# Attention before two MLPs: PSUM banks divided three and three between scores and transpositions, and the first MLP tile's elementwise work one slot earlier

**Profile.** How to read it: one execution, slowest core, us unless ns; L and a number is a source line. 1 busy time by engine, 2 the same in 40 slices (tenths; PEclk the granted TensorE clock), 3 DMA queues, 4 the chain that set the end, 5 groups by cost and what they waited for, 6 DMA issues and landing times.

```text
span 661.9 us, 8747 instructions
## 1 busy us (share of the span) xinstructions
PE 637.5 (96%) x3230; PEld 527.5 (80%) x3230; DVE 401.7 (61%) x744; ACT 320.5 (48%) x581; POOL 188.6 (28%) x201
## 2 busy tenths in 40 slices
PE   9889998999999999999999999999999999999998
PEld 7767777877667888888888888888888888888886
DVE  4555555499999999998899885444432222232222
ACT  6556666565666777776777643222222222222222
POOL 8986881023342000000000247887400000000000
PEclk9899999999999999999999999999999999999999
DMA  6435533001111000000000013333000000010001
GB/s 196 118 125 152 157 109 96 17 17 47 48 34 48 1 1 0 2 0 1 0 1 2 16 49 99 93 96 95 1 32 33 0 1 1 0 65 0 1 0 65
DMA packets 27739, 30.08 MB, mean 45 GB/s; under 512 B 14640, under 2 KB 15152, under 8 KB 27696
## 3 DMA queue, kind: packets, MB, share of 16 engines
q1 hardware_dynamic: 27696, 29.52, 14.7%
HBM read 26.36 MB, written 3.15 MB: 45 GB/s over the span
## 4 chain that ended last, share of the span: by engine, by line
PE 85%; DVE 13%; issue 1%; ACT 0%
PE ps L537 34%; PE ps L577 20%; PE ps L555 15%; PE ps L480 6%; PE ps L435 4%; PE ps L456 4%; DVE g_lo L899 3%; DVE qs L833 2%; DVE pv L858 1%; DVE pv L843 1%; DVE qs L854 1%; DVE qs L851 1%; PE ps L418 1%; DVE pv L841 1%; PE ps L507 1%; DVE p_sb L823 1%
## 5 line engine op out<-in xcount | busy, mean ns | idle before, releaser
L537 PE MATMUL ps<-x_hi,wi_hi 128*128 128x512 f32 x384 | 150.0, 391 | 0.0
L537 PE MATMUL ps<-x_hi,wi_lo 128*128 128x512 f32 x384 | 150.0, 391 | 0.0
L537 PE MATMUL ps<-x_lo,wi_hi 128*128 128x512 f32 x384 | 149.4, 389 | 0.0
L924 DVE TENSOR_TENSOR g_lo<-pv,g_hi 128x512 fp32r<-128x512 f32 x48 | 35.3, 735 | 172.3 <-ACT g_hi L751 172.3
L555 PE MATMUL ps<-g_hi,wo 128*128 128x512 f32 x384 | 127.7, 393 | 6.1 <-DVE g_lo L899 6.1
L751 ACT ACTIVATE g_hi<-pv 128x512 fp32r<-128x512 f32 x48 | 30.4, 633 | 198.5 <-PE ps L577 190.7
L577 PE MATMUL ps<-wo,g_hi 128*128 128x512 f32 x384 | 126.0, 390 | 0.0
L555 PEld LDWEIGHTS ps<-g_hi,wo 128*128 128x128 f32 x384 | 72.1, 188 | 25.9 <-POOL wo L401 10.9
L537 PEld LDWEIGHTS ps<-x_lo,wi_hi 128*128 128x128 f32 x384 | 72.5, 189 | 15.3
L537 PEld LDWEIGHTS ps<-x_hi,wi_lo 128*128 128x128 f32 x384 | 72.1, 188 | 15.1
L577 PEld LDWEIGHTS ps<-wo,g_hi 128*128 128x128 f32 x384 | 72.1, 188 | 14.9
(11 more groups left out here) (80 smaller groups left out, 945.0 us busy)
## 6 DMA issues: line engine op xcount, KB each, us to landing
raw<-in_w_in_dram SPq DMA_DIRECT2D x32, 256.0 KB, 3.0
raw<-in_w_out_dram SPq DMA_DIRECT2D x32, 256.0 KB, 2.6
v_sb<-in_v_t_dram SPq DMA_DIRECT2D x12, 256.0 KB, 3.3
out_dram<-raw SPq DMA_DIRECT2D x12, 256.0 KB, 2.3
k_raw<-in_k_f_dram SPq DMA_DIRECT2D x11, 264.0 KB, 4.8
q_raw<-in_q_f_dram SPq DMA_DIRECT2D x11, 256.0 KB, 4.9
k_raw<-in_k_f_dram SPq DMA_DIRECT2D x2, 132.0 KB, 2.4
q_raw<-in_q_f_dram SPq DMA_DIRECT2D x2, 128.0 KB, 2.5
```

What stands on the lines that cost most here:

```text
L537: last = nc.tensor.matmul(ps[:, bank, :], wt[:, f, w], xt[:, d, t], start=(k == 0), stop=(k == 3 * KT - 1))
L924: nc.vector.tensor_tensor(g_lo[:, n % 2, :], pv[:, n % 2, :], fl(g_hi[:, n % 2, :]), ALU.subtract).then_inc(glo2_done, 1)
```

**Timings so far.**

- time before, median of 3 runs: 664.29 us (664.14 to 664.45)
- time of the profiled execution: 663.67 us
- its span in the profile: 661.9 us
- TensorE (PE) busy: 637.5 us, 96% of the span
- VectorE (DVE) busy: 401.7 us, 61%
- ScalarE (ACT) busy: 320.5 us, 48%
- GpSimd (POOL) busy: 188.6 us, 28%
- granted TensorE clock, mean: 0.997 of full speed
- share of PE in the chain that ended last: 85% (DVE 13%, issue 1%)

**Computes.**

```python
def _attn_ref(q, k, v, n_sink, window):
    scores = (1.0 / np.sqrt(D)) * np.matmul(q, k.transpose(0, 1, 3, 2))
    keep = is_sink | in_window          # pos_k < 4, or 0 <= pos_q - pos_k < 128
    scores = np.where(keep, scores, -1e9)
    a = np.exp(scores - np.max(scores, axis=-1, keepdims=True))
    a = a / (np.sum(a, axis=-1, keepdims=True) + 1e-09)
    return np.matmul(a, v)

def _moe_ref(x, w_in, w_out, a, b):
    h = x @ w_in
    P = a[0] + a[1] * h + a[2] * h**2 + a[3] * h**3
    Q = 1.0 + np.abs(b[0]) * np.abs(h) + np.abs(b[1]) * h**2
    return (P / (Q + 1e-6)) @ w_out

def _moe2_ref(x, w_in, w_out):
    h = np.maximum(x @ w_in, 0.0)
    return (h * h) @ w_out
```

**Change tried.** Scores now use the banks 5, 6 and 7, one bank for each head in turn, so that the scores of pair p wait until the first head of pair p-1 is masked (before: both heads of pair p-2). Transpositions use the banks 0, 1 and 4 in turn, and only 0 and 1 for the last ones of each kind; a table holds each one's bank and the one that had the bank before it, whose reading it waits for. ScalarE's `head(0)` and VectorE's `make_q(0)` and `make_p(0)` move from slot 51 to slot 50, and `finish_g(0)` from slot 52 to slot 51, ahead of the last two normalisations, which stand in slot 52; `invert(0)` stays in slot 51.

```diff
--- before.py
+++ after.py
@@ -118,8 +118,8 @@
         ps = ctx.enter_context(nc.psum_tensor("ps", [128, 8, 512], f32))
 
 
-        S_BANK, S_RING = 4, 2
-        T_BANK, T_RING = 0, 2
+        S_BANK, S_RING = 5, 3
+        T_BANKS, T_BANKS_LATE = (0, 1, 4), (0, 1)
         O_BANK, O_RING = 2, 2
 
         H_BANK, H_RING = 4, 4
@@ -244,10 +244,22 @@
             if g == 2 and i - 1 in FAR:
                 t_order.append(("s", FAR.index(i - 1)))
 
+        T_PLACE, T_LAST = {}, {}
+        turn = 0
+        for kind, k in t_order:
+            banks = T_BANKS if kind == "p" and k < PAIRS_ALL - 3 or kind == "x" and k < NB - 3 or kind == "s" and k < len(FAR) - 1 else T_BANKS_LATE
+            bank = banks[turn % len(banks)]
+            turn += 1
+            T_PLACE[kind, k] = bank, T_LAST.get(bank)
+            T_LAST[bank] = kind, k
+
         def t_place(kind, k):
 
-            n = t_order.index((kind, k))
-            return T_BANK + n % T_RING, t_order[n - T_RING] if n >= T_RING else None
+            return T_PLACE[kind, k]
+
+        def s_bank(h):
+
+            return S_BANK + h % S_RING
 
 
         @block.sync
@@ -426,24 +438,28 @@
                 if i > 0 and g == 0:
                     pe.wait_ge(k_split, i)
                     pe.wait_ge(q_split, i)
-                if p >= S_RING:
-                    pe.wait_ge(masked, 2 * (p - S_RING + 1))
+                if 2 * p + 1 >= S_RING:
+                    pe.wait_ge(masked, 2 * p + 2 - S_RING)
                 for n, (qq, kk) in enumerate(((q_hi, k_hi), (q_lo, k_hi), (q_hi, k_lo))):
                     for a in range(2):
                         rows = slice(D * a, D * (a + 1))
-                        bank = S_BANK + (2 * p + a) % (2 * S_RING)
+                        bank = s_bank(2 * p + a)
                         last = nc.tensor.matmul(ps[:, bank, 0:len(slots) * cols].rearrange("p (j k) -> p j k", k=cols),
                                                 qq[rows, i % QB, g, :], kk[rows, blocks, g, 0:cols], start=(n == 0), stop=(n == 2))
                 last.then_inc(scored, 1)
 
+            def t_read(kind, k):
+                if kind == "p":
+                    pe.wait_ge(pt_ready, k + 1)
+                elif kind == "s":
+                    pe.wait_ge(pst_ready, k + 1)
+                else:
+                    pe.wait_ge(xa_lo, k + 1)
+
             def t_bank(kind, k):
                 bank, before = t_place(kind, k)
-                if before and before[0] == "p":
-                    pe.wait_ge(pt_ready, before[1] + 1)
-                elif before and before[0] == "s":
-                    pe.wait_ge(pst_ready, before[1] + 1)
-                elif before:
-                    pe.wait_ge(xa_lo, before[1] + 1)
+                if before:
+                    t_read(*before)
                 return bank
 
             def turn_p(p):
@@ -517,7 +533,10 @@
                 if m == 0:
                     if n < H_RING:
                         pe.wait_ge(xa_lo, CH // BLK)
-                        pe.wait_ge(masked, 2 * (PAIRS_ALL - S_RING) + n + 1)
+                        if bank in T_BANKS:
+                            t_read(*T_LAST[bank])
+                        else:
+                            pe.wait_ge(masked, max(h for h in range(2 * PAIRS_ALL) if s_bank(h) == bank) + 1)
                     else:
                         pe.wait_ge(p2_done, n - H_RING + 1)
                     if f == 0 and c > 0:
@@ -676,6 +695,8 @@
                     copy_turned(s - 3)
                 if s < PAIRS_ALL:
                     exp_pair(s)
+                if s == PAIRS_ALL + 2:
+                    head(0)
                 if g == 0 and i - 1 in FAR:
 
                     k, own = FAR.index(i - 1), window(i - 1)[2]
@@ -704,7 +725,6 @@
                     act.wait_ge(coef_in, 32)
                     nc.scalar.activation(cf[:, 4:6], coef[:, 4:6], ACT.Abs).then_inc(cf_ready, 1)
                 if s == PAIRS_ALL + 3:
-                    head(0)
                     invert(0)
                 if s == PAIRS_ALL + 4:
                     head(1)
@@ -821,7 +841,7 @@
                 for a in range(2):
                     h = 2 * g + a
                     nc.vector.tensor_tensor_reduce(out=p_sb[:, i % PB, h].rearrange("p j k -> p (j k)")[:, 0:n],
-                                                   in0=ps[:, S_BANK + (2 * p + a) % (2 * S_RING), 0:n],
+                                                   in0=ps[:, s_bank(2 * p + a), 0:n],
                                                    in1=mask[:, kind].rearrange("p j k -> p (j k)")[:, 0:n], scale=-SCALE, scalar=3.0e38,
                                                    op0=ALU.add, op1=ALU.min, accum_out=nmax[:, i % PB, h:h + 1]).then_inc(masked, 1)
 
@@ -888,10 +908,10 @@
                 if s == 3 * PAIRS:
                     dve.wait_ge(coef_in, 32)
                     nc.vector.tensor_scalar(cf[:, 0:4], coef[:, 0:4], -1.0, None, ALU.mult).then_inc(cf_ready, 1)
-                if s == PAIRS_ALL + 3:
+                if s == PAIRS_ALL + 2:
                     make_q(0)
                     make_p(0)
-                if s == PAIRS_ALL + 4:
+                if s == PAIRS_ALL + 3:
                     finish_g(0)
 
             def split_g(n):
```

**Estimate beforehand.** TensorE was taken to bound attention; six removed waits (-9.2 us) and the cost of the moved elementwise work (+0.6 us) summed to -8.6 us, giving 655.7 us, expected between 654.0 and 658.5 us.

**Effect.** Change in run time: -1.4%.

The changed kernel takes 655.46 us (median of 4 runs, 653.42 to 656.35) against 664.37 us before (median of 4, 664.14 to 665.11). The ratio is 0.986 with a 95% interval of 0.9834 to 0.9885, so it is 1.4% faster; the forecast was 655.7 us. The profiled execution took 656.05 us, with a span of 654.3 us. Its busy times are nearly those of before; what went is idle time of TensorE (24.4 us of the span before, 16.0 us now).

What follows compares the result with a forecast made beforehand.

Steps and rivals of the forecast that it cites:

- the sum: Whole kernel: -9.2 us for waits removed in attention, +0.6 us for moved elementwise work, together -8.6 us, giving 655.7 us.
- TensorE sets the pace in attention, so a wait removed there comes off the end: Attention: TensorE runs nearly without a gap and bounds it, so all 9.2 us of removed waits shorten the kernel.
- Six waits go, one stays, 9.2 us: Attention, quarter 3 of some blocks: six of seven TensorE waits for x_lo go, 1.54 us each; slot 47's stays.
- The scores' shorter ring costs nothing: Attention: scores in three banks cost nothing, as the first head's mask ends about 0.45 us after the scores.
- The moved elementwise work costs about 0.6 us: Handover to MLP 1: finish_g(0) ahead of the last normalisations delays them past TensorE's last transposition, costing about 0.6 us.

**Why the prediction was right.**

(A slot is one step of attention's pipeline, in which one pair of heads is scored; there are 48 and a few more to drain it.) The time fell from 664.37 to 655.46 us (ratio 0.986, 0.9834 to 0.9885), and 655.7 us was forecast. That the two agree to 0.2 us is luck in part: the terms of the sum were off by 0.2 and 0.3 us in the same direction, and the changed kernel's four runs lie 2.9 us apart, from 653.42 to 656.35 us, for a reason that is not in the sum (last point below). **The main cause: with a third PSUM bank for transpositions, TensorE no longer waits for VectorE to read the transposed rows (x, which VectorE turns into x_lo) out of the bank that the next probabilities need; six of seven such waits are gone.** In the profiles TensorE's waits for x_lo went from 10.8 us (7 times) to 1.6 us (once), and attention from slot 12 to the first up-projection from 92.12 to 82.73 us. With the banks alone, the moved work put back, the kernel took 654.69 us and this stretch 82.72 us. With scores in three banks, and the work moved as well, but transpositions still in two banks it took 663.98 us and the stretch 92.13 us, with all seven waits. With the work moved alone, on the old banks, it took 663.93 us. The kernel before took 663.84 us on the chip of these three.

Point by point:

- *TensorE sets the pace in attention, so a wait removed there comes off the end.* Right. Nothing downstream gave it back: from the first down-projection to the end the spans are 525.93 us before and 525.99 us after. The long stage behind attention, in which VectorE is the busy engine at first (49.2 us of the 50 from 150 to 200 us of the changed kernel's span) and TensorE later (all of the 50 from 250 to 300 us), simply starts earlier.
- *Six waits go, one stays, 9.2 us.* Right, and slightly more: 9.39 us. The average of 1.54 us that was multiplied by six mixes two sizes. Five of the six slots went from 3.91 to 2.28 us (scores to scores), 1.63 us each; in the sixth, whose scores have 128 columns instead of 264 and so take VectorE less time to mask, the trace shows a wait of 1.30 us, and it went from 3.33 to 1.98 us. Against that, slot 46 became 0.08 us longer. The wait that stays was found by counting turns in the new table: one counter runs through all transpositions, and the x of slot 46, one of the last of its kind, takes its bank from two only (turn 59, bank 1), while the probabilities of slot 47 take theirs from three (turn 61, bank 1 again). The trace has the wait there (1.58 us in slot 47). When the x of slot 46 got its turn among all three banks, that wait and the 0.08 us went as well: 81.03 us for the stretch, and 653.2 us in all.
- *The scores' shorter ring costs nothing.* Right. In the slot looked at, the first head's mask ends 1.2 us before the next scores start (89.37 against 90.55 us in the changed kernel), and the stretch with only that ring changed is as long as before, to 0.01 us.
- *The moved elementwise work costs about 0.6 us.* Right in direction and mechanism, but twice too large: 0.29 us (14.65 to 14.94 us between first up- and first down-projection; 14.95 us with the moved work alone on the old banks). The change puts finish_g(0), VectorE's last three operations on the first MLP tile, ahead of the last normalisations, and the forecast had these end later than TensorE would want them for the last transposition of x. Mis-sized was above all its start. The forecast let ScalarE's exponential, its input, come 0.75 us earlier; counted from the first up-projection its end moved from 8.83 to 7.71 us, 1.12 us earlier. By then VectorE still had an x_lo to do, so finish_g(0) started at 7.83 us, against the 8.1 us of the forecast, and took 2.1 us instead of 2.2. So the last normalisation ended at 11.5 us, against a forecast 11.9, and 0.06 us before that transposition, which was held up by about 0.2 us. The way on was as forecast: the x_lo behind it started at 12.89 us, where it had started at 12.60 before, and the first down-projection came 0.29 us later, too.
- *What the sum did not hold.* The profiled spans differ by 7.6 us and not by 9. The rest, 1.44 us, is in the first 30 us: slot 12 was reached at 29.20 us before and at 30.64 us after. TensorE's wait for GpSimd in slot 8 was 2.34 us before and 2.88 us after, and the granted clock over 15 to 30 us was 0.89 and 0.77. The profiles of the other kernels do not tie it to the change: the kernel with the banks alone shows 2.36 us and 0.89, and the one with two banks for transpositions, as slow as before, shows 2.89 us and 0.77. With four runs of the changed kernel a small part of it cannot be excluded, though: the mean granted clock of whole runs was 0.994 to 1.000 in them and 0.995 to 0.999 in the 19 runs of the kernel before.

The rule of the Trainium skill, page "PSUM — Partial Sum Buffer", section "PSUM bank collisions raise a hardware error", stands behind the waits: two engines must not be in one bank (and quadrant of partitions) at once, and software has to guard it by bank, not by address. This kernel guards by bank, and its trace shows what that costs (1.59 us of waiting for a 0.69 us read, because the read stands behind a mask of the same slot); what an unguarded access does no run here shows.

**What to carry to other kernels.**

When an engine that sets the pace waits for a buffer of a ring, ask what stands ahead of the reader on its own engine: here the read of 0.69 us stood behind a mask that itself needed the same slot's scores, so one more bank, one slot of distance, was worth the whole 1.6 us each time. (Another way to the same end, the read ahead of the mask on VectorE, was not tried.) Find the buffer to take it from by looking at how early its ring is free (1.2 us of slack for the scores), and write the ring's turns out by number, since an exception in the rule of turns can put two neighbours on the same bank and keep one wait. On TensorE, read small waits from the distance between starts: the 0.2 us by which the last transposition of x was held up stood in no list of waits, because the modelled length of the matmul before it hid all but 0.06 us.

**What the runs showed of the hardware.**

The length of one wait of TensorE near the start goes together with how fast the next microseconds are. In every profile TensorE waits in slot 8, for a time that differs, and what followed, from the scores of slot 8 to those of slot 12 (the same products in all of them), fell into three levels:

| kernel | wait in slot 8, us | slot 8 to slot 12, us | mean granted clock, 15 to 30 us |
|---|---|---|---|
| moved work alone | 1.53 | 8.62 | 1.00 |
| three banks for the tenth x | 1.72 | 10.15 | 0.89 |
| before | 2.34 | 10.16 | 0.89 |
| banks alone | 2.36 | 10.20 | 0.89 |
| changed | 2.88 | 11.26 | 0.77 |
| two banks for transpositions | 2.89 | 11.23 | 0.77 |

The stretch differs by up to 2.6 us, and not by kernel: those with three banks for transpositions stand in two of the levels, those with two banks in all three. The clock fell to 0.50 in or after each wait of 1.72 us and more, and did not after the one of 1.53 us. That the wait is what lowers it is suggested by this order and not shown, since no run set the wait and left the rest alone. The mean granted clock also orders the changed kernel's four runs: 653.42 us with a mean granted clock of 1.000, 654.87 us with 0.997, 656.05 and 656.35 us with 0.994.

The Trainium skill, page "TensorE: Matmul & The Clock Gate", section "What's actually happening", says that idleness takes the array to 1.2 GHz and sustained activity back to 2.4 GHz; these traces agree on both levels (0.50 and 1.00 of the full clock in the 1 us windows above). Whether matmuls whose results nobody uses, put into this wait, would take the spread away was not tried.
